# Attention scan and a two-layer mixture of experts on one core: member lists placed by one scan over sure members and ties; expert 0's second weights asked for behind its rows, its first three inner tiles made together

## What was changed

The list: sure members and ties are marked side by side in one pair of arrays, and one scan over both gives each its place; two matmuls over the pair replace two over the ties and a third that came in a visit of its own, so every list has one visit less. For the first list the threshold is compared without the mask of open tokens, and the expert's number is handed to the loader earlier. Expert 0: the load of w2 waits until the rows are asked for; h tiles 0, 1 and 2 are made together in three banks, first all products of high parts, then those with the low weights, then those with the low rows; ScalarE raises w2 behind the rows and between those tiles; the first visit for expert 1 goes from behind h3 to behind h4; 24 matmuls without use in place of 30. A spacer moves the weights to a multiple of 128 bytes. Left out below are the declarations, a memset of the scan's zero operand and the removal of names.

```diff
+def at_multiple(nc, sb, name, step):
+    rest = -(nc.sbuf_base + -nc.sbuf_base % 32) % step
+    if rest:
+        sb(name, [P, rest // 4])
...
-    VISITS, MARKS = 2 * ROUNDS + 4, 3 * ROUNDS + 4
-    VISITS_FIRST, MARKS_FIRST = 2 * ROUNDS + 4, 3 * ROUNDS + 3 + LIST_PARTS
+    VISITS, MARKS = 2 * ROUNDS + 3, 3 * ROUNDS + 3
+    VISITS_FIRST, MARKS_FIRST = 2 * ROUNDS + 3, 3 * ROUNDS + 2 + LIST_PARTS
...
+        at_multiple(nc, sb, "spacer", 128)
...
-            steps = [("h", 0), ("h", 1), ("h", 2)]
+            steps = [("h012", 0)]
...
             if last:
-                visits = {("h", 5): 0, ("h", 6): 1, ("y", 4): 2, ("g01", 0): 3}
+                visits = {("h", 5): 0, ("h", 6): 1, ("g01", 0): 2}
             elif start:
-                visits = {("h", 3): 0, ("y", 1): 1, ("y", 2): 2, ("h", 6): 3, ("h", 7): 4, ("y", 4): 5, ("y_end", 0): 6, ("y_end", 2): 7,
-                          ("g01", 0): 8, ("g", 2): 9, ("g", 4): 10, ("o", 0): 11, ("g", 6): 12, ("g", 7): 13, ("g", 8): 14, ("g", 9): 15}
+                visits = {("h", 4): 0, ("y", 1): 1, ("y", 2): 2, ("h", 6): 3, ("h", 7): 4, ("y", 4): 5, ("y_end", 0): 6, ("y_end", 2): 7,
+                          ("g01", 0): 8, ("g", 2): 9, ("g", 4): 10, ("o", 0): 11, ("g", 6): 12, ("o", 3): 13, ("g", 9): 14}
             else:
                 visits = {("h", 0): 0, ("o", MI - 2): 1, ("h", 2): 2, ("h", 3): 3, ("h", 4): 4, ("y", 1): 5, ("y", 2): 6, ("h", 6): 7,
-                          ("h", 7): 8, ("y", 4): 9, ("y_end", 0): 10, ("y_end", 2): 11, ("g01", 0): 12, ("g", 3): 13, ("o", 0): 14, ("o", 2): 15}
+                          ("h", 7): 8, ("y", 4): 9, ("y_end", 0): 10, ("y_end", 2): 11, ("g01", 0): 12, ("g", 3): 13, ("o", 2): 14}
...
                         sp.wait_ge(w1_upper, PIECES + 1)
                         sp.sem_inc(load_turn, 1)
+                else:
+                    sp.wait_ge(rows_asked, 1)
+                    sp.sem_inc(load_turn, 1)
                 sp.dma_start(w2_raw[:], w2[bass.ds(e, 1)].rearrange("a (k p) n -> p (a k) n", p=P)).then_inc(w2_loaded, 16)
...
+                    if kind == "h012":
+                        for n in range(3):
+                            read_h(k, n, start)
+                            if n:
+                                raise_second(k, n)
+                    elif kind == "h":
                         read_h(k, m, start)
...
-            raise_second(0, 0)
             for m in range(KD):
                 read_x(0, m, o_ps[m])
-            for piece in range(1, PIECES):
-                raise_second(0, piece)
+            raise_second(0, 0)
             expert(0, 0, True, True, False)
...
-                        nc.tensor.matmul(tie_ps[:, 0:tiles], not_before[:], tie_here[:], start=True, stop=True)
-                        ins = nc.tensor.matmul(tie_ps[:, tiles:2 * tiles], ones[:], tie_here[:], start=True, stop=True)
-                    elif at == 2:
-                        ins = nc.tensor.matmul(offset_ps, before[:], listed[:, tiles - 1:tiles], start=True, stop=True)
+                        hits = picked[:].rearrange("p a t -> p (a t)")
+                        nc.tensor.matmul(rank_ps[:, 0:2 * tiles], not_before[:], hits, start=True, stop=True)
+                        ins = nc.tensor.matmul(rank_ps[:, 2 * tiles:4 * tiles], ones[:], hits, start=True, stop=True)
...
-                keep_warm(30)
+                keep_warm(24)
...
+            def hidden_first(k):
+                for t in range(KD):
+                    pe.wait_ge(x_upper, k * KD + (t + 1))
+                    pe.sem_inc(pe_turn, 1)
+                    for m in range(3):
+                        nc.tensor.matmul(m_ps[m][:], w1_hi[:, t, m * P:(m + 1) * P], x_hi[:, t, :], start=(t == 0), stop=False)
+                for t in range(KD):
+                    pe.wait_ge(w1_split, k * PIECES + (t + 1))
+                    pe.sem_inc(pe_turn, 1)
+                    for m in range(3):
+                        nc.tensor.matmul(m_ps[m][:], w1_low[:, t, m * P:(m + 1) * P], x_hi[:, t, :], start=False, stop=False)
+                for m in range(3):
+                    for t in range(KD):
+                        if m == 0:
+                            pe.wait_ge(x_lower, k * KD + (t + 1))
+                            pe.sem_inc(pe_turn, 1)
+                        ins = nc.tensor.matmul(m_ps[m][:], w1_hi[:, t, m * P:(m + 1) * P], x_lo[:, t, :], start=False, stop=(t == KD - 1))
+                    ins.then_inc(mm_done, 1)
...
-                v.scalar_tensor_tensor(out=over_line[:, 0], in0=best_here, scalar=t, in1=open_tok[:], op0=ALU.is_ge, op1=ALU.mult)
-                then(v.scalar_tensor_tensor(out=over_line[:, 1], in0=best_here, scalar=t, in1=open_tok[:], op0=ALU.is_gt, op1=ALU.mult))
+                if fresh:
+                    v.tensor_scalar(over_line[:, 0], best_here, t, None, ALU.is_ge)
+                    then(v.tensor_scalar(over_line[:, 1], best_here, t, None, ALU.is_gt))
+                else:
+                    v.scalar_tensor_tensor(out=over_line[:, 0], in0=best_here, scalar=t, in1=open_tok[:], op0=ALU.is_ge, op1=ALU.mult)
+                    then(v.scalar_tensor_tensor(out=over_line[:, 1], in0=best_here, scalar=t, in1=open_tok[:], op0=ALU.is_gt, op1=ALU.mult))
...
+                def at_turn(out, tokens_at, op, hits):
+                    return v.scalar_tensor_tensor(out=out, in0=tokens_at, scalar=turn_max[:, 0:1], in1=hits, op0=op, op1=ALU.mult)
+                def name_expert():
+                    if not (isinstance(r, int) and r < 2):
+                        dve.wait_ge(w2_loaded, (r + -1) * 16)
+                    v.tensor_scalar(expert_no[slot][:], turn_max[:], -1.0, float(experts), ALU.mult, ALU.add).then_inc(expert_known, 1)
+                def mark_picked():
+                    at_turn(picked[:, 1], first[:], ALU.is_equal, tie_at)
+                    if fresh:
+                        at_turn(picked[:, 0], first[:], ALU.is_equal, over_line[:, 1]).then_inc(hit_ready, 1)
+                        return
+                    then(at_turn(sure[:], first[:], ALU.is_equal, over_line[:, 1]))
+                    v.scalar_tensor_tensor(out=picked[:, 0], in0=own[:], scalar=turn_max[:, 0:1], in1=sure[:],
+                                           op0=ALU.is_equal, op1=ALU.add).then_inc(hit_ready, 1)
+                def count_hits():
+                    at_turn(tie_earlier[:], first[:], ALU.is_gt, tie_at)
+                    v.tensor_copy(hit_sums[:].rearrange("p a e -> p (a e)"), sums_at)
+                    then(v.tensor_tensor(left[:], rem[:], sums_at[:, experts:2 * experts], ALU.subtract))
...
                 def take():
-                    then(v.tensor_tensor(taken_at, tie_earlier[:], accept_at, ALU.add))
-                    then(v.tensor_tensor(taken_at, taken_at, first[:], ALU.mult))
-                    then(v.tensor_tensor(own[:], own[:], taken_at, ALU.add))
-                def keep_out():
-                    return v.tensor_scalar(absent[:], member_at, -4096.0, 4095.0, ALU.mult, ALU.add)
-                def list_members():
-                    v.tensor_tensor_scan(listed[:], member_at, consts["zero_t"][:], 0.0, ALU.add, ALU.add).then_inc(hit_ready, 1)
+                    then(v.tensor_scalar(sure[:], place_by[:, 1], float(cap), None, ALU.is_lt))
+                    then(v.tensor_tensor(sure[:], tie_earlier[:], sure[:], ALU.add))
+                    then(v.tensor_tensor(sure[:], sure[:], first[:], ALU.mult))
+                    then(v.tensor_tensor(own[:], own[:], sure[:], ALU.add))
...
-                    mark_ties()
-                v.scalar_tensor_tensor(out=tie_earlier[:], in0=first[:], scalar=turn_max[:, 0:1], in1=tie_at, op0=ALU.is_gt, op1=ALU.mult)
-                v.tensor_copy(hit_sums[:].rearrange("p a e -> p (a e)"), sums_at)
-                then(v.tensor_tensor(left[:], rem[:], sums_at[:, experts:2 * experts], ALU.subtract))
+                    name_expert()
+                    mark_picked()
+                    count_hits()
+                else:
+                    count_hits()
+                    mark_picked()
+                then(v.tensor_tensor(tie_earlier[:], tie_earlier[:], over_line[:, 1], ALU.add))
                 if not fresh:
-                    mark_ties()
+                    name_expert()
                 dve.wait_ge(hit_ready, marks_till(r, 3 * rounds + 2))
-                v.scalar_tensor_tensor(out=sure[:], in0=first[:], scalar=turn_max[:, 0:1], in1=over_line[:, 1], op0=ALU.is_equal, op1=ALU.mult)
-                if not (isinstance(r, int) and r < 2):
-                    dve.wait_ge(w2_loaded, (r + -1) * 16)
-                v.tensor_scalar(expert_no[slot][:], turn_max[:], -1.0, float(experts), ALU.mult, ALU.add).then_inc(expert_known, 1)
-                then(v.scalar_tensor_tensor(out=tmp8[:], in0=turn[:], scalar=turn_max[:, 0:1], in1=left[:], op0=ALU.is_equal, op1=ALU.mult))
```

(60 more changed lines are left out.)

## What the kernel has to compute

```python
x = attn_out                      # 3072 tokens x 384, from a gated linear attention
logits = x @ w_gate               # 8 experts, cap = 3072 // 8 = 384 tokens each
for idx in np.argsort(-logits.flatten()):
    tok, e = idx // E, idx % E
    if assigned[tok] >= 0 or counts[e] >= cap: continue
    assigned[tok] = e; counts[e] += 1
for e in range(E):                # hidden width 1024
    out[assigned == e] = np.maximum(x[assigned == e] @ w1[e], 0) @ w2[e]
h = out @ w_in                    # 384 x 2048
g = np.where(h > 0, h, np.exp(np.minimum(h, 0)) - 1)
result = g @ w_out                # 2048 x 384
```

## Baseline

| | before |
|---|---|
| time, median of three | 811.93 us |
| the profiled execution: time, span | 811.95 us, 810.2 us |
| TensorE busy | 778.0 us, 96% |
| VectorE, ScalarE, GpSimd busy | 456.5, 465.9, 527.7 us |
| chain that ended last, by engine | PE 89%, DVE 5%, issue 3%, ACT 1% |
| closing logit known to list of expert 0 made | 151.2 to 162.5 us |
| first h matmul of expert 0 begins | 171.47 us |
| last slice of 20 us of the span | PE 70% busy, all others of the later part 90% or more |

### Profiler output for the unedited kernel

How to read it: one execution, slowest core, us unless ns; L and a number is a source line. 1 busy time by engine, 2 the same in 40 slices (tenths; PEclk the granted TensorE clock), 3 DMA queues, 4 the chain that set the end, 5 groups by cost and what they waited for, 6 DMA issues and landing times.

```text
span 810.2 us, 17682 instructions
## 1 busy us (share of the span) xinstructions
PE 778.0 (96%) x5989; PEld 742.6 (92%) x5989; DVE 456.5 (56%) x1138; ACT 465.9 (58%) x984; POOL 527.7 (65%) x500
## 2 busy tenths in 40 slices
PE   7999996399999999999999999999999999999997
PEld 6888885299999999999999999999999999999997
DVE  6999998785674576358535863585356513330001
ACT  5777775152774287428742873377337734763654
POOL 8888882567775378528852885288528863964564
PEclk9999998589999999999999999999999999999999
DMA  6777683230140041004000400040004004100000
GB/s 193 224 214 204 203 327 120 75 121 2 55 132 1 30 156 31 8 24 160 27 11 21 167 20 20 11 168 20 26 5 166 21 30 156 30 1 30 1 1 30
DMA packets 33739, 65.68 MB, mean 81 GB/s; under 512 B 4560, under 2 KB 20944, under 8 KB 33280
## 3 DMA queue, kind: packets, MB, share of 16 engines
q1 hardware_dynamic: 27072, 50.36, 19.2%
q0 software_dynamic: 3136, 9.64, 3.7%
q10 hardware_dynamic: 3456, 4.72, 1.6%
HBM read 55.26 MB, written 9.44 MB: 80 GB/s over the span
## 4 chain that ended last, share of the span: by engine, by line
PE 89%; DVE 5%; issue 3%; ACT 1%; SPq 1%; POOL 0%; DMA 0%; POOLq 0%; DVEq 0%; ACTq 0%
PE o_ps L1500 8%; PE o_ps L1502 8%; PE o_ps L1501 8%; PE m_ps L1480 6%; PE m_ps L1484 6%; PE m_ps L1488 6%; PE o_ps L1440 4%; PE m_ps L1422 3%; PE m_ps L1420 3%; PE o_ps L1442 3%; PE o_ps L1441 3%; PE m_ps L1423 3%; PE a_ps L640 3%; PE y_ps L607 2%; PE last_bank L1480 2%
## 5 line engine op out<-in xcount | busy, mean ns | idle before, releaser
L1096 POOL TENSOR_TENSOR t_lo<-whole,t_hi 128x384 fp32r<-128x384 f32 x190 | 212.3, 1120 | 86.3 <-ACT t_hi L1185 84.6
L1128 POOL TENSOR_TENSOR whole<-whole,below 128x384 f32<-128x384 f32 x126 | 136.6, 1084 | 132.0 <-ACT below L1225 130.2
L1500 PE MATMUL o_ps<-w_out_hi,t_hi 128*128 128x384 f32 x375 | 126.8, 338 | 0.3 <-POOL t_lo L1096 0.2
L1502 PE MATMUL o_ps<-w_out_hi,t_lo 128*128 128x384 f32 x375 | 125.6, 335 | 0.0
L1501 PE MATMUL o_ps<-w_out_low,t_hi 128*128 128x384 f32 x375 | 125.4, 334 | 0.0
L1480 PE MATMUL m_ps<-y_hi,w_in_hi 128*128 128x384 f32 x288 | 99.7, 346 | 0.0
L1484 PE MATMUL m_ps<-y_hi,w_in_low 128*128 128x384 f32 x288 | 96.6, 335 | 0.0
L1221 ACT ACTIVATE whole<-m_ps 128x384 f32<-128x384 f32 x96 | 47.1, 490 | 65.5 <-PE m_ps L1488 63.3
L1184 ACT ACTIVATE whole<-m_ps 128x384 f32<-128x384 f32 x48 | 23.6, 492 | 92.6 <-PE m_ps L1420 83.4
L1225 ACT ACTIVATE below<-below 128x384 f32<-128x384 f32 x127 | 66.8, 526 | 16.7 <-ACT below L1222 0.8
L1500 PEld LDWEIGHTS o_ps<-w_out_hi,t_hi 128*128 128x128 f32 x375 | 70.4, 188 | 1.4 <-issue 0.9
(11 more groups left out here) (288 smaller groups left out, 1884.8 us busy)
## 6 DMA issues: line engine op xcount, KB each, us to landing
w_raw<-w SPq DMA_DIRECT2D x16, 1536.0 KB, 7.0
f_in<-f_t SPq DMA_DIRECT2D x48, 96.0 KB, 2.3
k_in<-k_t SPq DMA_DIRECT2D x48, 96.0 KB, 2.5
q_in<-q_t SPq DMA_DIRECT2D x48, 96.0 KB, 2.4
v_in<-v_rows SPq DMA_DIRECT2D x24, 192.0 KB, 2.8
x_scratch<-x_row ACTq DMA_DIRECT2D x24, 192.0 KB, 2.5
w_in_raw<-w_in SPq DMA_DIRECT2D x1, 3072.0 KB, 11.3
w_out_raw<-w_out SPq DMA_DIRECT2D x1, 3072.0 KB, 21.3
```

The source lines that it names most:

```text
L1096: nc.gpsimd.tensor_tensor(t_lo[n % RING][:], whole[n % 3][:], t_hi[n % RING][:], ALU.subtract).then_inc(lo_made, 1)
L1128: nc.gpsimd.tensor_tensor(tile[:], tile[:], below[m % 2][:], ALU.subtract).then_inc(g_made, 1)
L1500: nc.tensor.matmul(o_ps[t][:], hi[:, rows], w_out_hi[:, m, :], start=(m == 0), stop=False)
L1502: ins = nc.tensor.matmul(o_ps[t][:], lo[:, rows], w_out_hi[:, m, :], start=False, stop=(m == MI - 1))
```

## Timing with the edit

The kernel needs nearly the same time, 0.14% more.

The changed kernel took 813.08 us (median of 19 executions, 811.74 to 813.77), the kernel before 811.71 us (811.42 to 812.29, 19 executions beside it): a ratio of 1.0014, interval 1.0007 to 1.0020. It is slower by a little over 1 us, and it scatters: 6 executions lie at 811.7 to 812.3 us and 13 at 812.9 to 813.8 us, while the kernel before has one group. The profiled execution (811.94 us, span 810.2 us) is one of the lower group.

The account below looks back on a forecast made before the run. TensorE was taken as the bound after expert 0 has begun, so only an earlier y stage of expert 0 and less TensorE work per list help: 0.8 + 1.3 = 2.1 us, giving 809.8 us, range 808.3 to 811.5 us.

Parts of the forecast that it names:

- The list of expert 0 ends 1.1 us earlier: VectorE's chain for expert 0: dropped matmul visit, about five small operations and earlier comparison bring ids, gather forward 1.1 us.
- the easier comparison with the closing logit: Expert 0's list: the earlier comparison, counted at 0.2 us of the gain.
- The rows also no longer share the queues with w2: Expert 0's gathers: with fewer idle matmuls and high parts first, h tiles begin some 2.3 us earlier.
- GpSimd, which makes the low part of h0, sets the first y tile: Expert 0's first y tile needs t_lo from GpSimd, which moves by 1.1 us alone; TensorE idles about 2 us before.
- took most of that back, as forecast: Expert 0: the visit moved behind h 4 no longer fills a gap and takes back some 0.6 us.
- 0.8 us for expert 0: Expert 0's share of the gain: 0.6 us net, with 0.2 us for the comparison.
- One visit less is worth 1.3 us: Lists on TensorE: removing the visit's idle weight load saves 1.1 us over seven lists, with its matmul 1.3 us.
- The rival named in the prediction: Lists late at fewer visits, TensorE waiting once per expert: 0.5 us each, about 813.8 us; slower given 0.05 overall.

## Review

### Why the prediction was wrong

The forecast was 809.8 us, 2.1 us faster, with slower at 5 in 100; the kernel came out about 1.1 to 1.4 us slower. The main cause is the load of w2, the second weights, for expert 0. It was taken to go out behind the gathers of the rows and so to stay out of their way, and its new place was given no cost. In the trace of the changed kernel it went out at 162.97 us, between the first gather (162.05) and the second (163.31), and filled the queues: the second gather took 6.80 us, and TensorE waited 2.31 us for it. With the load's wait taken out again, so that w2 is asked for right behind w1 as before, the kernel took 811.11 us against 813.00. About 0.9 us of these 1.9 us are in the profiles of the two (first y tile at 177.29 us against 178.12, executions of 810.99 us against 811.93); the rest is a second, slower group of executions of the changed kernel, for which see the clock below.

Point by point:

- **The list of expert 0 ends 1.1 us earlier.** Right, and more: the slots stand 1.38 us earlier, 1.24 us of it by the change. But the easier comparison with the closing logit, counted at 0.2 us, gave nothing by itself. Its first operation took 1.03 us before and 1.03 us after, both times while a subtraction on GpSimd ran to its end.
- **"The rows also no longer share the queues with w2", so the h tiles begin 2.3 us earlier.** This is the step that failed. The order of the program was read as the order of the requests. The h tiles began at 171.77 us, 0.30 us later than before.
- **GpSimd, which makes the low part of h0, sets the first y tile.** Right as a limit: with w2 early again, the first y tile began at 177.29 us, waiting 0.24 us for GpSimd. In the changed kernel it did not act: the h tiles came so late that GpSimd waited 0.80 us for h0 and TensorE went from them to the first y tile without a wait. Of the 1.35 us that GpSimd was ahead, 0.56 us remained at the first y tile (178.12 us against 178.68), and the visit moved behind it, 0.74 us long in the kernel before, took most of that back, as forecast. What the forecast counted as 0.8 us for expert 0 was 0.09 us at its last y tile.
- **The clock.** Missed altogether, and it makes the median: 13 of 19 executions lie at 812.9 to 813.8 us and 6 at 811.7 to 812.3 us. A version that differs only behind the first list was profiled in an execution of 813.03 us: TensorE waited 2.89 us for the rows and the granted clock was 0.57 over 4 us soon after, with 15 matmuls done in place of 23, about 1.4 us. The rows were not later there; the clock had risen sooner in the row of 24 idle matmuls, which took 6.33 us in place of 6.95 and so left more to wait. With 38 idle matmuls in place of 24, no execution lay above 812.61 us, where 7 of 11 of the changed kernel's had lain at 812.67 us or above. The changed kernel's own long executions were not caught in a profile, so for them this is drawn from those two runs. The Trainium skill ("TensorE: Matmul & The Clock Gate", section "What's actually happening") says that the throttled state is the default and that activity releases it, with only two states; the windows at 0.50 and 1.00 agree. Cutting the idle matmuls from 30 to 24 made the wait longer just where the rows had become late.
- **One visit less is worth 1.3 us.** The mechanism was right and the size off. From expert 1 to expert 4 the changed kernel gained 0.12, 0.12 and 0.08 us per list, not 0.19; over the lists behind expert 0 the kernel with both faults mended (w2 early, and the number handed over first, as told next) gained 0.66 us. Between the last y tiles of experts 4 and 5 that kernel lost 0.26 us and to expert 6 it won 0.32 us. The loss is one pause: a subtraction on GpSimd took 1.73 us in place of 1.01, and TensorE's next product began at 567.01 us, 0.31 us late. The changed kernel has the same pause at 648.55 us, one expert later. Why it moves is open.
- **The rival named in the prediction**, lists that come late at their visits, was not what happened. TensorE waited for no mark. What came late was the expert's number, which names the weights to load. Handed over behind the marks of its members, at 218.40 us and not at 217.29, it sent the load of w1 for expert 1 at 219.45 us and not at 218.32, ScalarE took it up at 226.31 us and not at 224.73, GpSimd asked for the rows 1.15 us later, and TensorE waited 0.45 us for them. With the number handed over first that wait was gone and the time fell from 813.00 to 812.41 us; with w2 early as well, from 811.11 to 810.39 us.

So the change is four things. The lists are better by 0.4 us alone (811.25 against 811.66, not clear of the noise) and by 0.85 us (810.78 against 811.63) with the number handed over first. The shorter row of idle matmuls and the moved visit together give about 0.45 us more (810.33 against 810.78 us). The tiles made together change nothing (810.39 with them against 810.33 without). And the load of w2, let loose between two gathers, costs 1.9 us.

### What to carry to other kernels

In this kernel a semaphore that GpSimd raised behind its DMA requests rose before two of the three had gone out. So look in the timeline for the load that such a semaphore releases and for the last request, and compare their starts. A transfer that is small but needed now must not meet a large one that has just begun: let the large one run far ahead. Here w2 behind w1 was nearly through when the rows came (811.11 us); just behind the first gather it cost 1.9 us (813.00), and behind all the rows it came too late for its own use (813.81). And where one operation hands a number to a loader, put it in front of the others: here it costs the chain 0.15 us, and the load of w1 goes out about a microsecond sooner.

### What was not expected of the hardware

- The semaphore that GpSimd raises behind three indirect DMA requests, the gathers, rose before the second and third of them ran: the load of w2 that it released went out at 162.97 us, they ran at 163.31 and 164.56 us. In two more profiles the distances are the same: 163.25 against 163.59 and 164.84 us, 163.36 against 163.69 and 164.94 us. The instruction that raises it stands behind them on the same engine.
- A gather that met a 1.5 MB load just begun got 7 of 514 packets from 166 to 168 us and landed after 6.80 us. In the kernel before, where that load had begun 6 us ahead of the first gather, none of the rows' packets ran from 164 to 166 us either, beside 477 of the load. With nothing beside it, all three gathers had landed within 3.2 us of the start of the third (164.62 to 167.85 us). What decides it between the queues no run here shows.
- Behind a wait of 2.89 us TensorE's granted clock was at half (1.2 of 2.4 GHz) for about 3.4 us, and this began only some 1.4 us after the work had begun again (170.59 and 172.0 us); behind waits of 2.05, 2.31 and 2.35 us, in other profiles, it was not. The clock also rose at different points of the same row of 24 idle matmuls, which took 6.95 us in one profile and 6.33 us in another.
- VectorE's operations on 128x24 elements in SBUF take 0.2 us, and 0.9 to 1.03 us when GpSimd works through a subtraction; there a compare against one number (1.03 us) was no faster than one with a second array (1.03 us).
